# Second-layer operand preparation: token sums in layer 1's last tile, weight remainders on GpSimd, the sixth unit one step later, and VectorE's additions over two blocks at once

## What was changed

- GpSimd makes all the token sums of the first duo before the weight work (11 subtractions in a row instead of 7, and 4 more later), and it makes the low parts of the weights of units 0 to 4, which VectorE made: 896 columns of single blocks and 1408 columns of sums for each unit.
- ScalarE copies the single blocks of unit `j` after step `2j+3` and, after the next step, the sums. In between come three copies of token operands. VectorE makes the 17 additions of unit `j+1` at the head of step `2j+5`, and waits there for the low part of the sums of unit `j`, as they share `w_sum`.
- Eleven token operands instead of seven are split before the second layer begins, in another order (`FIRST_USE`).
- The sums and splits of unit 5 move from round 0 to round 1, still on VectorE.
- In the later duos four token sums move from VectorE to GpSimd.
- VectorE's pieces of a round work on both blocks at once (128x768 instead of two of 128x384), so that each waits for the products of both.
- The scratch size of dynamic DMA is set to 512; buffers are rearranged.

```diff
+NEXT = {r: i for i, r in enumerate((10, 7, 11, 8))}
 PLAIN = {13: (1, 1), 14: (0, 1), 9: (1, 2), 3: (0, 0)}
-LATE = {10: ((1, 0), (1, 1)), 7: ((1, 2), (0, 2)), 11: ((0, 2), (0, 0)), 8: ((1, 2), (1, 0))}
-EARLY = 7
+FIRST_USE = USE[:7] + USE[11:] + USE[7:11]
+EARLY = 11
...
-        sums_in = sb("sums_in", [P, 4, HALF])
+        sums_in = sb("sums_in", [P, 7, HALF])
+        sums_next = sb("sums_next", [P, 5, HALF])
...
             def first_sums():
 
                 pool.wait_ge(x_lo_done, TILES * KT)
                 pool.wait_ge(kept_out, 32)
-                x12 = t_s[:, 1, :]
-                tt(x12, first_at(1, 0), first_at(0, 0), ALU.subtract).then_inc(xs_step, 1)
+                tt(xc_sum(12), first_at(1, 0), first_at(0, 0), ALU.subtract).then_inc(xs_step, 1)
                 tt(xc_sum(2), first_at(0, 2), first_at(0, 1), ALU.subtract).then_inc(xs_step, 1)
-                tt(xc_sum(10), first_at(1, 0), first_at(1, 1), ALU.subtract).then_inc(xs_step, 1)
+                tt(xc_sum(10), first_at(1, 0), first_at(1, 1), ALU.subtract)
                 pool.wait_ge(xs_step, 2)
-                tt(xc_sum(6), first_at(1, 1), x12, ALU.subtract).then_inc(xs_step, 1)
+                tt(xc_sum(6), first_at(1, 1), xc_sum(12), ALU.subtract).then_inc(xs_step, 1)
                 tt(xc_sum(0), first_at(1, 2), xc_sum(2), ALU.subtract).then_inc(xs_step, 1)
-                pool.wait_ge(xs_step, 5)
-                tt(xc_sum(4), first_at(0, 1), xc_sum(6), ALU.subtract).then_inc(xs_step, 1)
+                pool.wait_ge(xs_step, 4)
+                tt(xc_sum(4), first_at(0, 1), xc_sum(6), ALU.subtract)
                 tt(xc_sum(5), first_at(1, 1), xc_sum(0), ALU.subtract).then_inc(xs_done, 1)
+                tt(xc_sum(1), first_at(0, 0), first_at(1, 2), ALU.subtract)
+                tt(xc_sum(11), first_at(0, 2), first_at(0, 0), ALU.subtract)
+                tt(xc_sum(8), first_at(1, 2), first_at(1, 0), ALU.subtract)
+                tt(xc_sum(7), first_at(1, 2), first_at(0, 2), ALU.subtract).then_inc(xl_done, 1)
 
             def sums_ahead(p):
 
-                s0 = 6 + 5 * (p - 1)
+                s0 = 4 + 4 * (p - 1)
                 pool.wait_ge(raw_in, 16 * p)
                 if p == 1:
-                    pool.wait_ge(w2_lo_done, NF2)
+                    pool.wait_ge(w2_lo_done, NF2 - 1)
+                else:
+                    pool.wait_ge(xc_lo_done, 15 * p)
                 tt(ahead(12), raw_at(1, 0), raw_at(0, 0), ALU.subtract).then_inc(xs_step, 1)
                 tt(ahead(2), raw_at(0, 2), raw_at(0, 1), ALU.subtract).then_inc(xs_step, 1)
-                tt(ahead(1), raw_at(0, 0), raw_at(1, 2), ALU.subtract).then_inc(xs_step, 1)
+                tt(ahead(1), raw_at(0, 0), raw_at(1, 2), ALU.subtract)
                 pool.wait_ge(xs_step, s0 + 2)
                 tt(ahead(6), raw_at(1, 1), ahead(12), ALU.subtract).then_inc(xs_step, 1)
                 tt(ahead(0), raw_at(1, 2), ahead(2), ALU.subtract).then_inc(xs_step, 1)
-                pool.wait_ge(xs_step, s0 + 5)
+                pool.wait_ge(xs_step, s0 + 4)
                 tt(ahead(4), raw_at(0, 1), ahead(6), ALU.subtract)
                 tt(ahead(5), raw_at(1, 1), ahead(0), ALU.subtract).then_inc(xs_done, 1)
...
+            def sums_beside(p):
+
+                if p == 1:
+                    pool.wait_ge(w2_lo_done, NF2)
+                tt(ahead(10), raw_at(1, 0), raw_at(1, 1), ALU.subtract).then_inc(xl_done, 1)
+                tt(ahead(7), raw_at(1, 2), raw_at(0, 2), ALU.subtract).then_inc(xl_done, 1)
+                tt(ahead(11), raw_at(0, 2), raw_at(0, 0), ALU.subtract).then_inc(xl_done, 1)
+                tt(ahead(8), raw_at(1, 2), raw_at(1, 0), ALU.subtract).then_inc(xl_done, 1)
+
+            def w2_low_single(j):
+
+                pool.wait_ge(w2_one_done, j + 1)
+                lo, raw_lo = j * W2F, (j % 2) * INC + RAW2["1a"]
+                tt(w_lo[:, lo:lo + W_SUMS], inbuf[:, raw_lo:raw_lo + W_SUMS],
+                   w_hi[:, lo:lo + W_SUMS].bitcast(F32), ALU.subtract)
+
+            def w2_low_sums(j):
+                pool.wait_ge(w2_hi_done, j + 1)
+                lo = j * W2F
+                tt(w_lo[:, lo + W_SUMS:lo + W2F], w_sum[:, :],
+                   w_hi[:, lo + W_SUMS:lo + W2F].bitcast(F32), ALU.subtract).then_inc(w2_lo_done, 1)
...
-            for r in USE[:EARLY]:
+            for j in range(NF2 - 1):
+                w2_low_single(j)
+                for r in FIRST_USE[:EARLY][max(0, 3 * j - 3):3 * j]:
+                    xc_rest(0, r)
+                if j < NF2 - 2:
+                    w2_low_sums(j)
+            for r in FIRST_USE[EARLY:]:
                 xc_rest(0, r)
-            for r in USE[EARLY:10]:
-                xc_rest(0, r)
-            pool.wait_ge(val_done, TILES * NF1)
-            tt(xc_sum(7), first_at(1, 2), first_at(0, 2), ALU.subtract).then_inc(xl_done, 1)
-            xc_rest(0, 7)
-            pool.wait_ge(out_done, TILES)
-            pool.wait_ge(h_lo_done, TILES * NF1)
-            tt(xc_sum(1), first_at(0, 0), first_at(1, 2), ALU.subtract).then_inc(xl_done, 1)
-            tt(xc_sum(11), first_at(0, 2), first_at(0, 0), ALU.subtract).then_inc(xl_done, 1)
-            tt(xc_sum(12), first_at(1, 0), first_at(0, 0), ALU.subtract).then_inc(xl_done, 1)
-            tt(xc_sum(8), first_at(1, 2), first_at(1, 0), ALU.subtract).then_inc(xl_done, 1)
-            for r in USE[11:]:
-                xc_rest(0, r)
+            w2_low_sums(NF2 - 2)
...
-            def w2_high(j):
+            def w2_high_single(j):
 
                 act.wait_ge(stage2_in[j % 2], 16 * (j // 2 + 1))
                 lo, raw_lo = j * W2F, (j % 2) * INC + RAW2["1a"]
-                copy(w_hi[:, lo:lo + W_SUMS], inbuf[:, raw_lo:raw_lo + W_SUMS])
+                copy(w_hi[:, lo:lo + W_SUMS], inbuf[:, raw_lo:raw_lo + W_SUMS]).then_inc(w2_one_done, 1)
+
+            def w2_high_sums(j):
+                lo = j * W2F
                 act.wait_ge(w2_step, 17 * (j + 1))
-                copy(w_hi[:, lo + W_SUMS:lo + W2F], w_sum[:, 0:W2F - W_SUMS]).then_inc(w2_hi_done, 1)
+                copy(w_hi[:, lo + W_SUMS:lo + W2F], w_sum[:, :]).then_inc(w2_hi_done, 1)
...
-                        w2_high((f - 3) // 2)
+                        w2_high_single((f - 3) // 2)
+                        for r in FIRST_USE[:EARLY][max(0, 3 * (f - 5) // 2):3 * (f - 3) // 2]:
+                            xc_high(0, r)
                     else:
-                        for r in USE[:EARLY][f - 4:f - 2]:
-                            xc_high(0, r)
+                        w2_high_sums((f - 4) // 2)
...
-            for r in USE[EARLY:11]:
+            for r in FIRST_USE[EARLY:]:
                 xc_high(0, r)
             for n in range(DUOS * ROUNDS):
                 p, d = n // ROUNDS, n % ROUNDS
@@ -947,9 +977,6 @@
                     o_copy(n, 0)
                 copy_p13(n, 0)
                 copy_p13(n, 1)
-                if n == 0:
-                    for r in USE[11:]:
-                        xc_high(0, r)
                 if late:
                     xc_high(p + 1, 13)
                     xc_high(p + 1, 10)
@@ -957,8 +984,10 @@
                 copy_p4(n, 1)
                 if copies:
                     o_copy(n, 1)
+                if n == 1:
+                    w2_high_single(NF2 - 1)
                 if n == 0:
-                    w2_high(NF2 - 1)
+                    w2_high_sums(NF2 - 2)
                 if late:
                     xc_high(p + 1, 4)
                     xc_high(p + 1, 0)
@@ -966,6 +995,8 @@
                     xc_high(p + 1, 14)
                 if copies:
                     o_copy(n, 2)
+                if n == 1:
+                    w2_high_sums(NF2 - 1)
...
+            def w2_first(j):
+
+                w = functools.partial(w2_raw, j)
                 dve.wait_ge(stage2_in[j % 2], 16 * (j // 2 + 1))
                 if j > 0:
                     dve.wait_ge(w2_hi_done, j)
                     dve.wait_ge(w2_lo_done, j)
...
...
             def before_step(f):
                 def go():
                     if f == 5:
                         set_flag()
                     if f % 2 == 1:
-                        w2_sums((f - 3) // 2)
-                    else:
-                        w2_low((f - 4) // 2)
+                        w2_first((f - 3) // 2)
+                        w2_second((f - 3) // 2)
+                        w2_third((f - 3) // 2)
+                        w2_fourth((f - 3) // 2)
                 return go
 
-            layer1(TILES - 1, {1: sum_violations, **{f: before_step(f) for f in range(3, NF1)}})
-
-            def add_a2(n, u):
-                i = 2 * n + u
+            def w2_last_low_single():
+
+                j = NF2 - 1
+                dve.wait_ge(w2_one_done, j + 1)
+                lo, raw_lo = j * W2F, (j % 2) * INC + RAW2["1a"]
+                tt(w_lo[:, lo:lo + W_SUMS], inbuf[:, raw_lo:raw_lo + W_SUMS],
```

(196 more changed lines are left out.)

94 lines of the change are left out of this document (27 added, 67 removed).

## The computation

```python
for t in range(S):                                  # attention
    state = alpha[:, :, t, :, None] * state + np.einsum('bhd,bhe->bhde', k[:, :, t], v[:, :, t])
    y[:, :, t] = np.einsum('bhd,bhde->bhe', q[:, :, t], state)
gate = 1.0 / (1.0 + np.exp(-(x @ w_gate)))          # layer 1
x = gate * (x @ w_val) @ w_out
h = np.maximum(np.maximum(x @ w1, x @ w2), x @ w3)  # second layer
return h @ w_out2
```

## Where the time went without the edit

| what | value |
|---|---|
| median of 3 runs | 834.48 us (833.41 to 836.19) |
| the profiled execution: its own time, its span | 835.62 us, 833.8 us |
| TensorE matmul busy | 806.8 us (97%) |
| VectorE busy | 543.0 us (65%) |
| ScalarE busy | 318.2 us (38%) |
| GpSimd busy | 194.8 us (23%) |
| TensorE busy in 540 to 550, 550 to 560, 560 to 565, 570 to 575 us | 4.42 of 10, 8.02 of 10, 1.30 of 5, 2.35 of 5 us |
| granted clock in 540 to 550, 550 to 560, 565 to 570, 575 to 580 us | 0.88, 0.78, 0.69, 0.66 |
| TensorE busy from 600 to 820 us | 219 of 220 us |
| TensorE's longest wait near the change: `ps_sc` (product 13 of round 0) for the ScalarE copy `t_r` | 6.2 us, ends at 551.67 us |
| the same wait in round 0, later: `ps_gv` for VectorE `t_s` behind the sums of unit 5 | 3.8 us, ends at 563.50 us |
| first matmul of round 1 | 577.14 us |

### Profiler output for the unedited kernel

The page is one execution under the profiler, slowest core; times in us unless marked ns, Lnnn a source line. Parts: engine busy times, 40 slices in busy tenths (PEclk is TensorE's granted clock), DMA queues, the critical chain, the costliest instruction groups (busy, mean ns, idle before and its releaser), DMA issues.

```text
span 833.8 us, 17138 instructions
## 1 busy us (share of the span) xinstructions
PE 806.8 (97%) x6781; PEld 738.0 (89%) x6781; DVE 543.0 (65%) x1296; ACT 318.2 (38%) x619; POOL 194.8 (23%) x199
## 2 busy tenths in 40 slices
PE   8999999999999999999999999958999999999997
PEld 7899999999999987788878888747999999999996
DVE  8787555555667546555563367857687678678676
ACT  4655334333344343334333334353442353353330
POOL 1000111011112002100120031172463564564110
PEclk9999999999999999999999999988999999999999
DMA  7451111111111211410110311211002101200001
GB/s 292 145 206 49 55 49 49 56 48 50 55 49 50 66 41 49 153 49 11 48 49 11 133 39 38 77 64 50 2 1 65 50 2 39 77 1 29 30 0 59
DMA packets 15394, 49.66 MB, mean 60 GB/s; under 512 B 2224, under 2 KB 5808, under 8 KB 14544
## 3 DMA queue, kind: packets, MB, share of 16 engines
q1 hardware_dynamic: 15248, 48.49, 16.6%
q10 hardware_dynamic: 64, 0.05, 0.0%
HBM read 39.09 MB, written 8.26 MB: 57 GB/s over the span
## 4 chain that ended last, share of the span: by engine, by line
PE 84%; DVE 9%; issue 3%; ACT 2%; POOL 1%; DMA 0%; ACTq 0%; DVEq 0%
PE ps_gv L1542 21%; PE ps_out L1566 16%; PE ps_gv L1548 10%; PE ps_pair L1684 4%; PE ps_out L1684 4%; DVE w_sum L1215 4%; PE ps_out L1656 3%; PE ps_out L1658 3%; PE ps_out L1657 3%; PE ps_gv L1658 2%; PE ps_gv L1657 2%; PE ps_gv L1656 2%; PE ps_pair L1516 1%; ACT w_hi L680 1%; PE ps_pair L1498 1%
## 5 line engine op out<-in xcount | busy, mean ns | idle before, releaser
L1542 PE MATMUL ps_gv<-x_hi,w_hi 128*128 128x384 f32 (+1 forms) x504 | 182.7, 363 | 1.2 <-ACT x_hi L680 1.1
L1542 PE MATMUL ps_gv<-x_hi,w_lo 128*128 128x384 f32 (+1 forms) x504 | 180.5, 358 | 0.0
L1548 PE MATMUL ps_gv<-x_lo,w_hi 128*128 128x384 f32 (+1 forms) x504 | 153.4, 358 | 0.0
L1120 DVE TENSOR_TENSOR h_sb<-act_sb,ps_gv 128x384 f32<-128x384 f32 (+1 forms) x84 | 51.2, 609 | 112.9 <-PE ps_gv L1548 112.9
L680 ACT ACTIVATE h_hi<-h_sb 128x384 fp32r<-128x384 f32 (+1 forms) x84 | 48.0, 571 | 161.1 <-DVE h_sb L1120 160.8
L1542 PEld LDWEIGHTS ps_gv<-x_hi,w_hi 128*128 128x128 f32 x504 | 94.6, 188 | 10.6 <-ACT w_hi L680 1.3
L1542 PEld LDWEIGHTS ps_gv<-x_hi,w_lo 128*128 128x128 f32 x504 | 94.7, 188 | 8.0
L1548 PEld LDWEIGHTS ps_gv<-x_lo,w_hi 128*128 128x128 f32 x504 | 93.3, 188 | 8.8
L729 ACT ACTIVATE act_sb<-ps_gv 128x384 f32<-128x384 f32 (+1 forms) x84 | 45.0, 536 | 130.5 <-PE ps_gv L1548 130.5
L578 POOL TENSOR_TENSOR inbuf<-inbuf,decay 112x512 f32<-112x512 f32 x18 | 23.2, 1289 | 286.6 <-DVE decay L1006 268.5
L1084 DVE TENSOR_TENSOR h_lo<-h_sb,h_hi 128x384 fp32r<-128x384 f32 (+1 forms) x84 | 52.0, 619 | 49.8 <-ACT h_hi L680 49.8
(11 more groups left out here) (265 smaller groups left out, 1739.7 us busy)
## 6 DMA issues: line engine op xcount, KB each, us to landing
inbuf<-att_in SPq DMA_DIRECT2D x23, 704.0 KB, 4.7
mid<-w SPq DMA_DIRECT2D x12, 576.0 KB, 7.5
inbuf<-att_in SPq DMA_DIRECT2D x23, 256.0 KB, 2.9
inbuf<-w SPq DMA_DIRECT2D x6, 768.0 KB, 4.2
out<-acc SPq DMA_DIRECT2D x24, 192.0 KB, 1.9
kept<-mid SPq DMA_DIRECT2D x3, 1152.0 KB, 4.2
raw<-kept SPq DMA_DIRECT2D x3, 1152.0 KB, 5.2
mid<-att_in SPq DMA_DIRECT2D x1, 704.0 KB, 8.8
```

Source lines behind the costliest of these rows:

```text
L1120: nc.vector.tensor_tensor(h_sb[:, 0:w], act_sb[:, 0:w], ps_val[:, 0:w], ALU.mult).then_inc(h_done, 1)
L1542: mm(bank, w_at(half, f, c + k * P, total=total), x_hi[:, k, 0:w], start=(k == 0 and half == 0), stop=False)
L1548: return mm(bank, w_at(0, f, c + k * P, total=total), x_lo[:, k, 0:w], start=False, stop=(k == KT - 1))
```

## On the chip

The edit cost 1.1% of the run time.

| | before | changed |
|---|---|---|
| median | 833.94 us (833.40 to 836.19) | 844.39 us (843.22 to 845.76) |
| span of the profiled execution | 833.8 us | 843.2 us |
| VectorE busy | 543.0 us | 516.6 us |
| GpSimd busy | 194.8 us | 231.2 us |

The changed kernel takes 1.0113 times as long (95% interval 1.0098 to 1.0129), 10.4 us more by the medians. The forecast was 838 us in a range that ended at 846: the way was right, the size was not (3.5 us forecast).

The account below looks back on a forecast made before the run. TensorE was taken to bound the kernel except from about 543 to 580 us. Terms +5 (layer 1's end to product 13), -7.5 (round 0), +4 (round 1) and +2 gave about +3.5 us: 838 us, range 828 to 846.

Parts of the forecast that it names:

- a few tenths each, 1.5 us: Later rounds: the double-width VectorE pieces cost a few tenths of a microsecond per round, 1.5 us in all.
- half a microsecond at the end: Tail behind the last round: the double-width pieces cost 0.5 us there.
- the prediction's terms add to +1.5 us: Sum without wide pieces' +2: +5 to product 13, -7.5 in round 0, +4 in round 1.
- a loop of 14.6 us for two steps: Last tile of layer 1: ScalarE copy, GpSimd subtractions, 17 additions and h take 14.6 us per two steps.
- not 10: Layer 1's end: about 10 us later, from the slower two-step loop and a later start of the first pair.
- 12.4 us: Last tile: the time two steps took before, against which the 14.6 us loop was set.
- the contention of VectorE with GpSimd in round 1: Round 1: an addition beside GpSimd's subtractions takes about 1.05 us instead of 0.25; TensorE waits about 4 us more.
- TensorE's wait of 6.2 us behind GpSimd's late token sum: After layer 1: wait for a ScalarE copy stuck behind a GpSimd sum; early operand splits shrink it to about 3 us.
- 18 us instead of 25.5: Round 0, free of unit 5: product 13 to round 1 takes about 18 us, a gain of 7 to 8 us.
- not 5: Layer 1's end to product 13: +5 us, as the shorter wait takes back 5 of the 10 us lost.
- 4 us for the 17 additions of unit 5: Round 1: unit 5's additions fall beside GpSimd's subtractions, so TensorE waits about 4 us more.
- the three single events: Layer 1's end to product 13 +5 us, round 0 -7.5 us, unit 5 in round 1 +4 us.

## Looking back

### Why the prediction was wrong in size

**Main cause.** The change costs 10.4 us because VectorE's pieces of a round work on both blocks at once. With one-block pieces put back and all else kept, the kernel takes 831.1 us, 13 us less and 0.9951 times the time before. Wide pieces alone on the kernel before cost 13 us (848.56 us, 1.0161 times). All the rest of the change together gains 4 us (831.1 against 835.4 us of the kernel before, taken beside it).

**The term that failed.** The prediction gave the wide pieces "a few tenths each, 1.5 us" for the later rounds and half a microsecond at the end. It worked out no wait for them, and ten rounds of "a few tenths" would already be more than 1.5 us. Measured are 8.3 us in rounds 2 to 11, 0.83 each, and parts of the time of rounds 0 and 1, at which the prediction had put nothing for them (1.5 and 2.7 us, by the run with narrow pieces). VectorE has time to spare: the changed kernel keeps it busy for 516.6 us instead of 543.0 and is slower. What counts is the delay through a row of pieces that VectorE works off in fixed order. VectorE's timeline of the changed kernel, round 4, from product 7 to the piece `t_r` that frees product 8:

```profile
662.98 0.95 DVE L1351 TENSOR_TENSOR t_p<-t_p,ps_gv 128x768 f32<-128x768 f32 x1 [1.12 <-PE ps_gv L1679]
664.06 0.95 DVE L1357 TENSOR_TENSOR t_p<-t_p,ps_out 128x768 f32<-128x768 f32 x1
665.15 0.96 DVE L1371 TENSOR_TENSOR t_z<-t_z,t_p 128x768 f32<-128x768 f32 x1
666.20 0.95 DVE L1381 TENSOR_TENSOR t_z<-t_z,ps_three 128x768 f32<-128x768 f32 x1
667.13 0.96 DVE L1363 TENSOR_TENSOR t_r<-ps_out,t_r 128x768 f32<-128x768 f32 x1
```

The same row of pieces in the kernel before, its first and its last:

```profile
659.46 1.07 DVE L1305 TENSOR_TENSOR t_p<-t_p,ps_gv 128x384 f32<-128x384 f32 x2 [1.00 <-PE ps_gv L1658]
...
663.62 1.08 DVE L1317 TENSOR_TENSOR t_r<-ps_out,t_r 128x384 f32<-128x384 f32 x2 [0.18 <-PE ps_out L1658]
```

TensorE's rows, the first matmul of product 7 and that of product 8, of the changed kernel and of the kernel before:

```profile
661.68 0.33 PE L1677 MATMUL ps_gv<-xc_x,w_hi 128*128 128x384 f32 x1
...
668.15 0.44 PE L1677 MATMUL ps_out<-xc_h,w_hi 128*128 128x384 f32 x1
```

```profile
658.74 0.33 PE L1656 MATMUL ps_gv<-xc_x,w_hi 128*128 128x384 f32 x1
...
664.98 0.33 PE L1656 MATMUL ps_out<-xc_h,w_hi 128*128 128x384 f32 x1
```

The wide chain starts 1.30 us behind product 7's first matmul (662.98 and 661.68), because it waits for both blocks; the narrow one starts 0.72 us behind it (659.46 and 658.74). Wide pieces that depend on one another start 1.05 to 1.09 us apart, narrow pairs 0.93 to 1.04. (`t_r` reads none of the results before it in this list, only product 12 and its own earlier value; it is late because it stands behind them in VectorE's order.) At the end product 8 of the first block waits for the second as well: `t_r` is there at 668.09 us, 6.41 us behind product 7's start, where the first half was there after 5.44 us (663.62 + 0.56 - 658.74). TensorE has 6.24 us of work between the two products (664.98 less 658.74, without a wait). The narrow chain had 0.8 us of slack in this round; the wide one has none. In rounds where VectorE also adds output tiles the wait before product 8 grows to 0.5 to 0.8 us. With only the three pieces in front of products 3 and 8 narrow, the kernel took 835.7 us.

The waits account for the loss. Matmuls of the second layer start 0.17 us apart where nothing stops them, in both kernels. Over rounds 2 to 11, the time by which TensorE's starts lie further apart adds up to 11.2 us in the changed kernel and to 3.1 before, 8.0 of the 8.3 us. In the changed kernel it lies nearly all at two places: 4.0 us before product 3 (0.37 to 0.44 in every round, of which the profile shows at most 0.20 as a wait, while the next starts are slow) and 7.1 us before product 8 (0.33 to 1.07).

The Trainium skill, Perfetto Trace Analysis, section Optimizing Scalar/DVE Operations, has this rule: larger operations help where the engine is saturated, and if it is not but causes bubbles on others, "breaking up instructions may allow work to be completed sooner". By that rule, the runs agree, by 13 us in both directions.

**What hid part of the error.** Without the wide pieces the prediction's terms add to +1.5 us, and the runs show a gain of 4. So the wide pieces were missed by 11 us and everything else by about 6 the other way; the total is as near as it is by luck.

**The last tile: mechanism right, main reason not.** The prediction let the additions of a unit wait for GpSimd's low part of the unit before, in a loop of 14.6 us for two steps (its terms add to 14.4). The trace shows 14.52 us and a wait of 4.18 us. Layer 1 ended 7.2 us later, not 10. The prediction compared each pair of steps with 12.4 us, which only the last pair took before; the others took 13.2. By VectorE's starts on `h`, the layer lost 3.1 us up to step 3 and 4.1 us from there to step 11. With the low parts back on VectorE the layer still ended 5.8 us late, and the kernel gained only 1.0 to 1.6 us. The larger part is token work that came into this tile: GpSimd's four additional sums stretch VectorE's first seven additions from 2.31 to 5.58 us, and behind them `h` of step 3 is 3.1 us late. The other 2.8 us of the 5.8 come with a third token split in each pair of steps; that this is their cause is not shown. The prediction named the contention of VectorE with GpSimd in round 1 and not here.

**Round 0: right.** The prediction let TensorE's wait of 6.2 us behind GpSimd's late token sum go, and gave 18 us instead of 25.5 from product 13 to the first matmul of round 1. The wait is gone, and the time is 18.3 us (554.01 to 572.30), with 1.5 us of wide pieces in round 0. Product 13 starts 2.3 us later than before, not 5, because layer 1 lost less than forecast. By VectorE's last piece, round 0 ended 4.6 us earlier than before. This is what pays in the rest of the change: with narrow pieces, the low parts on VectorE and unit 5 back in round 0 the kernel takes 831.5 us, 0.9957 times the time before.

**Round 1: the unit's price right, the total by luck.** The prediction gave 4 us for the 17 additions of unit 5, at 1.05 us for one beside GpSimd. Up to 1.1 us for one were measured, though not for all: the first seven took 3.15 us together. The round takes 3.4 us longer with the unit in it (24.6 and 21.2 us, with narrow pieces and the low parts on VectorE). The 5.5 us that the changed kernel lost in round 1 lie near 4 by luck: 2.7 of them are the wide pieces, and the round is 1.5 us shorter than before when the unit is not in it, which sets off about half of that. Those 1.5 us (21.2 and 22.7) go with a full clock at its start, where the kernel before shows 0.66 in 575 to 580 us. The move of the unit as a whole, round 0's gain included, is worth no more than 1.4 us (830.08 and 831.47 us).

### What to carry to other kernels

Joining two instructions saves time only on the engine that executes them; where another engine waits for the first half, the joined one delays its release by the wait for the second input and by its own second half. Before pieces are joined, compare the delay through the row of pieces that stand before the release in the engine's order with the work that the waiting engine has in between: a slack of 0.8 us was gone, and at 0.83 us a round the loss came to 8 us. And price each part of a change by the stretch it repeats in: ten rounds of "a few tenths" outweighed the three single events on which most of the forecast was spent.

### What the runs showed of the hardware

VectorE additions with both inputs in SBUF, 0.2 us apart otherwise, take about 1.05 us each while GpSimd subtracts, one for each GpSimd instruction; a wide piece on two SBUF operands took 1.21 to 1.72 us beside GpSimd and 0.96 without, and pieces with an operand in PSUM kept their 0.95 us. The Trainium skill, SBUF — State Buffer, section SBUF: two separate sides, says that a VectorE instruction with two SBUF inputs and a GpSimd instruction that reads SBUF exclude each other for the whole instruction; the traces agree.

TensorE's clock did not follow the length of a wait alone. Behind waits of 1.97 and 1.99 us in layer 1 it stayed at 1.00. Behind waits of 1.24 and 1.72 us in round 0 it stayed there too. Behind the 3.07 us at 548.97 us and 1.5 and 0.6 us in round 1 the changed kernel's stretches show a mean between the two levels (1.2 and 2.4 GHz), the granted clock being the share of full speed before the last two columns:

```profile
550.00:555.00 5.00, 4.90 (x17) 3.82 (x16) 0.21 (x1) 5.00 (x15) 4.59 (x4) 0.66 0.00 0
...
585.00:590.00 5.00, 3.93 (x15) 3.61 (x16) 4.57 (x6) 0.93 (x1) 0.00 (x0) 0.77 0.00 0
...
620.00:820.00 200.00, 194.69 (x1097) 189.12 (x1096) 129.76 (x147) 71.28 (x158) 92.55 (x92) 1.00 0.09 30
```

Two kernels with narrow pieces and the low parts on VectorE differ only in the place of unit 5, and both have a wait of 1.6 us that ends at 547.6 us. In the one traced execution of each the clock was 0.72 and 1.00 in the same stretch, 550 to 555 us. The last row of the three is of the later rounds: the clock is full there, and TensorE is busy for 194.7 of 200 us, where it was 199.1 before. The loss of the wide pieces is waiting, not clock.
